# Scattering five token tiles in one window, three of the normalising multiplies on GpSimd, stores queued behind weight loads

## The edit

All five scatters are issued after the mask of window 4, where three were issued there and two after that of window 5. In the first stage the multiplies of the first three pairs of heads go from VectorE to GpSimd, one window later; VectorE still makes the sum and the reciprocal. On SyncE's queue a store of an output tile stands after the expert loads of its window instead of before them.

```diff
+        rden_ready = sem("rden_ready")
...
@@ sync: beside @@
-                if m:
-                    for k in downs_at(m - 1, w):
-                        if k % THIRDS == THIRDS - 1:
-                            store(m - 1, k // THIRDS)
                 if m == 0 and w - 1 in WO_AT[:-2]:
                     raw(FC + WO_AT.index(w - 1) + 2)
                 if W_EXP <= w < W_LATE:
...
                     if 2 * k + RING + 2 >= 4 * NE and 2 * k + RING < 4 * NE:
                         late_experts(m)
+                if m:
+                    for k in downs_at(m - 1, w):
+                        if k % THIRDS == THIRDS - 1:
+                            store(m - 1, k // THIRDS)
@@ gpsimd @@
+            def normalise(hp):
+                pool.wait_ge(out_copied, (hp + 1) * VT)
+                pool.wait_ge(rden_ready, hp + 1)
+                hs = slice(2 * hp, 2 * hp + 2)
+                nc.gpsimd.tensor_tensor(xn[:, :, :].rearrange("p t (h d) -> p t h d", h=H)[:, :, hs, :], xu[:, :, hs, 0:D],
+                                        rden[:, :, hs].unsqueeze(3).to_broadcast([P, NT, 2, D]), ALU.mult).then_inc(xn_ready, 1)
...
                 if w == W_PLACE + 1:
-                    scatter(m, range(0, 3))
-                if w == W_PLACE + 2:
-                    scatter(m, range(3, NT))
+                    scatter(m, range(NT))
...
                     if n == 2:
                         zero_scratch()
+                    if c == 0 and 0 <= w - (WIN - 5) < HP - 1:
+                        normalise(w - (WIN - 5))
@@ vector: normalise @@
                 link(nc.vector.tensor_scalar(rden[:, :, hs], xu[:, :, hs, D], 1e-9, None, ALU.add))
+                if m == 0 and hp < HP - 1:
+                    nc.vector.reciprocal(rden[:, :, hs], rden[:, :, hs]).then_inc(rden_ready, 1)
+                    return
                 link(nc.vector.reciprocal(rden[:, :, hs], rden[:, :, hs]))
+                if m == 0:
+                    dve.wait_ge(xn_ready, HP - 1)
                 nc.vector.tensor_tensor(xn[:, :, :].rearrange("p t (h d) -> p t h d", h=H)[:, :, hs, :], xu[:, :, hs, 0:D],
```

## What the kernel has to compute

```python
scores = scale * np.matmul(q, k.transpose(0, 1, 3, 2))
kth = np.partition(scores, -top_k, axis=-1)[..., -top_k:-top_k + 1]
scores = np.where(scores >= kth, scores, -1000000000.0)
attn = np.exp(scores - np.max(scores, axis=-1, keepdims=True))
attn = attn / (np.sum(attn, axis=-1, keepdims=True) + 1e-09)
attn_out = np.matmul(attn, v)
...
x = attn_out.transpose(0, 2, 1, 3).reshape(B * S, H * D)      # 2304 x 512
do_compute = x @ w_skip > 0
xc = x[do_compute]
logits = xc @ w_gate
e_idx = np.argmax(logits, axis=1)
...
for e in range(E):                                            # 8 experts, 512 -> 1024 -> 512
    mask = e_idx == e
    h = np.maximum(xc[mask] @ w1[e], 0.0)
    y[mask] = gate_w[mask, None] * (h @ w2[e])
out[do_compute] = xc + y
...
g = x @ w_gate                                                # second layer, 512 -> 1536
silu = g * (1.0 / (1.0 + np.exp(-g)))
return silu * (x @ w_val) @ w_out
```

## The kernel as it stood

| | |
|---|---|
| time, median of 3 runs | 1315.45 us (1311.9 to 1317.69) |
| profiled execution | 1313.89 us, span 1312.1 us |
| TensorE (PE) busy | 1163.2 us, 89% |
| VectorE (DVE) busy | 889.3 us, 68% |
| GpSimd (POOL) busy | 667.5 us, 51% |
| ScalarE (ACT) busy | 565.9 us, 43% |
| first stage, 10 to 207 us | DVE 196.44 of 197.00 us, POOL 151.71, PE 148.18 |
| second stage, 207 to 490 us | PE 252.68 of 283.00 us, DVE 225.92, POOL 166.41 |

### Its profile

One profiled execution on the slowest core, in us unless ns is written; L12 is line 12 of the kernel. 1 busy time (PEld: TensorE's weight loads), 2 busy tenths in 40 slices (PEclk: granted clock), 3 DMA queues, 4 the chain that ended last, 5 costly groups with the idle time before them and its releaser, 6 DMA issues.

```text
span 1312.1 us, 32434 instructions
## 1 busy us (share of the span) xinstructions
PE 1163.2 (89%) x13156; PEld 988.5 (75%) x13156; DVE 889.3 (68%) x1851; ACT 565.9 (43%) x1152; POOL 667.5 (51%) x455
## 2 busy tenths in 40 slices
PE   6777777799789997999899997999899998879998
PEld 4445446677679985878689985887789987758997
DVE  8999999977697689877487679866687530003210
ACT  5677765555453344555353244554453221111122
POOL 5977775877672346756473346755672221010023
PEclk9899986799789988999999998999999999999999
DMA  3654327599444352999444343899233368975411
GB/s 120 250 188 145 126 100 279 186 391 389 163 143 148 129 196 91 329 339 341 177 151 155 130 174 111 282 365 323 89 128 129 135 241 299 390 253 176 167 73 33
DMA packets 127199, 263.46 MB, mean 201 GB/s; under 512 B 8823, under 2 KB 25591, under 8 KB 126784
## 3 DMA queue, kind: packets, MB, share of 16 engines
q1 hardware_dynamic: 118240, 245.42, 53.0%
q0 software_dynamic: 3520, 11.52, 2.6%
q10 hardware_dynamic: 5280, 4.33, 1.1%
HBM read 233.33 MB, written 31.07 MB: 202 GB/s over the span
## 4 chain that ended last, share of the span: by engine, by line
PE 59%; issue 14%; DVE 10%; DMA 9%; POOL 5%; ACT 2%; SPq 0%; ACTq 0%; DVEq 0%; POOLq 0%
PE pA L1254 8%; PE pC L1266 7%; DVE wk L946 4%; PE psTU L1191 3%; PE psTU L1175 3%; DMA e<-in_w 3%; PE psS L1166 3%; DVE m L937 2%; PE pC L1317 2%; PE pD L1317 2%; PE pD L1318 2%; PE pC L1318 2%; PE pC L1319 2%; PE pD L1319 2%; PE pA L1317 2%
## 5 line engine op out<-in xcount | busy, mean ns | idle before, releaser
L583 POOL TENSOR_SCALAR sc<-sc,m 128x576 f32<-128x576 f32 x144 | 249.1, 1730 | 244.5 <-DVE m L937 152.9
L937 DVE MAX8 m<-wk 128x8 f32<-128x576 f32 x432 | 310.8, 748 | 0.1
L946 DVE MATCH_REPLACE8 wk<-m,wk 128x576 f32<-128x576 f32 x288 | 214.4, 745 | 0.0
L585 POOL TENSOR_TENSOR ex<-sc,ex 128x576 f32<-128x576 f32 x144 | 205.2, 1425 | 12.0
L937 DVE MAX8 m<-sc 128x8 f32<-128x576 f32 x144 | 108.8, 756 | 81.0 <-ACT sc L666 80.4
L1175 PE MATMUL psTU<-cs,ex 128*128 128x128 f32 x720 | 114.7, 294 | 50.2 <-POOL ex L585 48.5
L615 POOL TENSOR_TENSOR al<-a,ah 128x512 fp32r<-128x512 f32 x48 | 62.7, 1307 | 185.0 <-ACT ah L790 185.0
L1175 PEld LDWEIGHTS psTU<-cs,ex 128*128 128x128 f32 x720 | 92.0, 151 | 81.5 <-POOL ex L585 70.6
L677 ACT ACTIVATE pT<-psTU 128x640 f32<-128x640 f32 x144 | 101.5, 705 | 114.6 <-PE psTU L1175 111.3
L666 ACT ACTIVATE sc<-psS 128x576 f32<-128x576 f32 x144 | 93.8, 651 | 110.5 <-POOL ex L585 77.3
L1191 PEld LDWEIGHTS psTU<-vb,pT 128*64 128x64 f32 x2560 | 95.1, 148 | 55.3 <-ACT pT L677 30.0
(11 more groups left out here) (167 smaller groups left out, 2551.4 us busy)
## 6 DMA issues: line engine op xcount, KB each, us to landing
e<-in_w SPq DMA_DIRECT2D x120, 1024.0 KB, 9.0
wh<-wh_scratch SPq DMA_DIRECT2D x48, 512.0 KB, 3.7
wl<-wl_scratch SPq DMA_DIRECT2D x48, 512.0 KB, 4.6
more<-in_w SPq DMA_DIRECT2D x12, 1024.0 KB, 14.7
rq<-in_qx SPq DMA_DIRECT2D x32, 320.0 KB, 4.4
rk<-in_kx SPq DMA_DIRECT2D x32, 288.0 KB, 4.2
wh_scratch<-wh SPq DMA_DIRECT2D x12, 512.0 KB, 2.7
wl_scratch<-wl SPq DMA_DIRECT2D x12, 512.0 KB, 4.2
```

The costliest lines, as they stand in the source:

```text
L583: nc.gpsimd.tensor_scalar(sc[n % SB][:, :], sc[n % SB][:, :], m8[n % SB][:, TOPK - 1:TOPK], None, ALU.is_ge).then_inc(mask_ready, 1)
L585: nc.gpsimd.tensor_tensor(ex[n % 2][:, 0:S], sc[n % SB][:, :], ex[n % 2][:, 0:S], ALU.mult).then_inc(probs_ready, 1)
L937: nc.vector.max(m8[n % SB][:, 8 * r:8 * r + 8], (wk[n % 2] if r else sc[n % SB])[:, :]).then_inc(done, 1)
L946: nc.vector.match_replace(out=wk[n % 2][:, :], in_to_replace=m8[n % SB][:, 8 * r:8 * r + 8], in_values=(wk[n % 2] if r else sc[n % SB])[:, ...
```

## Measured

New time over old: 0.9938, so faster.

The changed kernel takes 1306.5 us (median of 9 runs, 1298.92 to 1310.01) against 1315.21 us before (9 runs, 1311.5 to 1319.18). The ratio is 0.9938 with a 95% interval of 0.9918 to 0.9958. The profiled execution took 1307.3 us, its span 1305.5 us.

The account below looks back on a forecast made before the run. VectorE was taken to pace the first stage, and TensorE to wait for sorted tokens in the routed stages. Terms 2.5, 2.5 and 0 sum to 5.0 us, 4 kept: 1315.45 - 4 = 1311.5 us, range 1306.5 to 1316.5.

Parts of the forecast that it names:

- The multiplies: First stage, paced by VectorE: moving three multiplies of 0.83 us each to GpSimd saves 2.5 us.
- The scatter: Sixth window of three routed stages: tokens come sooner, mask and attention product later; gain 0.5 us, perhaps 1 in each other, 2.5 in all.
- The stores: SyncE's queue: output stores behind the experts' loads matter little, since loads wait for buffers about as long; counted 0.
- One us taken off for later waits: After the summed gains: later waits for expert weights can absorb some, so 4 of 5.0 us were kept.
- The way to the other side: Routed stages: later mask leaves VectorE without copied scores, 2.6 us lost in each, normalising gains nothing: 1323 us; slower by over 0.5% 0.08.

## Afterwards

### Why the prediction was right in direction and too small

The main cause of the 8.2 us is that the five scatters are issued in one go: that alone took 1306.25 us, ratio 0.9939, 8.0 us less (4.7 to 11.3). TensorE had waited 3.2 to 4.0 us for the sorted tokens in each of the three routed stages; that wait was what ended the sixth window, and it is gone. With all scatters a window later instead, TensorE waited 6.4 to 6.9 us for them and the kernel took 12.3 us more.

- **The multiplies, predicted 2.5 us.** Right. The trace shows 2.9 us: three windows, each shorter by the multiply (1.08 us for the first, 0.83 for the others) and a little for the wait ahead of it. GpSimd took 1.26 us for one and didn't become the limit. In time the part alone gave a ratio of 0.9987 (0.9959 to 1.0014), which agrees with it and doesn't show it.
- **The scatter, predicted 0.5 us in the first routed stage and about 1 us in each of the others, 2.5 us: this term was mis-sized.** Alone it measured 8.0 us; 5.0 of them can be seen in the traces up to the first expert. The prediction's reasoning, that the tokens come earlier while the mask, and with it the attention product, comes later, was right. In the second stage the load of the tokens is issued 3.6 us sooner (predicted 2.6), the product ends 2.2 us later (predicted 2.6), and the tokens are turned 1.0 us earlier; in the others 0.5 and 1.7, which makes 3.2 us in sum for the predicted 2.5. What the sum left out is TensorE's clock, the other 1.8 us. Behind the wait for the tokens TensorE ran at the lower of its two levels (granted 0.50 to 0.54, 1.2 of 2.4 GHz) and took 2.9 to 3.1 us from the tokens to the first expert. Without the wait it ran at the full clock in the third and fourth stage (0.99 to 1.00) and took 2.2 us; in the second it stayed low and took 2.9. Keeping TensorE busy with useless products during the old wait, with the scatter in two parts as before, brought the same stretch to 2.5 and 2.2 us in these two stages, so it is the standing still ahead of it that costs the clock. (In the fourth stage of both kernels an earlier wait, for the probabilities of the same window, had lowered the clock too; without the wait for the tokens TensorE had it back by the time it turned them.) The Trainium skill's page "TensorE: Matmul & The Clock Gate", section "What's actually happening", says the same: "the default state is throttled, and activity releases the throttle", with 1.2 and 2.4 GHz as the two states that one sees; the trace agrees, with score products of 0.44 us after the wait and 0.30 us without it.
- **The 5.0 us against the timed 8.0.** 2.9 and 5.0 us make 7.9, near the 8.2 measured for the whole; but the scatter alone was timed at 8.0. The 5.0 lie within its interval. In the means of three traces each, the lead goes on growing through the experts, from 5.0 us at the first expert to about 8 us at window 21. Some 1.6 us of that is in window 20 of the fourth stage. There TensorE stops for 1.6 to 2.7 us, for nothing that the profile shows, in all three traces with the scatter in two parts and in two of the three with it in one; the stop comes and goes with edits that don't touch it. How much of the rest belongs to the scatter stays open.
- **The stores, predicted 0.** Nothing measured speaks against it: alone 1313.5 us, ratio 0.9999 (0.9971 to 1.0027).
- **One us taken off for later waits.** Wrong: nothing was given back that could be measured. The prediction kept 4 us and 8.2 came. The median of 1306.5 us is exactly the lower end of the stated range, so it was luck as much as margin that the range held it. The likeliest case was put within 0.5%; the kernel is 0.62% faster, with an interval of 0.42 to 0.82% that the 0.5 lies in.
- **The way to the other side, VectorE running out of copied scores.** It didn't happen; VectorE even had its eight small table operations of that window in 1.4 us instead of 3.0 in the second stage, since they now run beside scatters. I took that for the missing gain. It wasn't: with these operations put back beside GpSimd's mask they took 2.4 us, the next mask came 1.1 us later, and the kernel took 1303.27 us, no more than with the whole change.

### What to carry to other kernels

Where TensorE stands still for several microseconds ahead of a dense stretch, taking the wait away can be worth more than the time it moves the start by: price the work behind it at both levels of the clock, from rows of either, and look whether an earlier wait had already cost the clock. When two waits are traded against each other (here the mask's for the tokens'), take both from a common starting point in each trace, since a difference of two late timestamps holds everything that happened before. A faster small operation on an engine with room behind it is no gain until the engine that ends the window is shown to wait for it.

### What the runs showed of the hardware

Some of VectorE's small operations wait for GpSimd's large ones. In the kernel before, this one ended as the mask's first operation (started at 230.19 us, 1.73 us long) did:

```profile
231.30 0.64 DVE L1037 TENSOR_SCALAR tab<-r_er 1x8 int32<-1x8 f32 x1
```

Beside an indirect DMA's issue the same operation took 0.16 us. Not all wait: a reduction to 128x8 took 0.22 us beside the same mask and beside the issue alike. The passes of the search (MAX8, MATCH_REPLACE8) took their 0.75 us beside either. The Trainium skill's page "SBUF — State Buffer", section "Terms", calls the port pair of VectorE and GpSimd "Lock-allocated, exclusive, held for the full instruction"; the 0.64 against 0.16 us agree for this operation.

Useless products in a wait can shorten a kernel: 12 of them in each of three stages, ratio 0.9915 (0.9891 to 0.9939); under 2 us of the 11 are seen ahead of the experts, and where the rest comes from stays open.

Single executions of one kernel differ by more than the parts of this change: the kernel before ran in 1305.72 to 1323.36 us over 35 runs, the slower ones at the lower mean granted clock (correlation -0.75). So parts of 1 to 3 us are to be read from their own windows in the trace, not from the end.
